# The next pair's second q tile is loaded ahead of the rows of v

### What does this kernel compute?

```python
q_bits = (einsum(q, proj) > 0)            # 6 bits; k_bits the same
mask = q_bucket[:, :, :, None] == k_bucket[:, :, None, :]
scores = where(mask, scale * q @ k.T, -1e9)
attn = softmax(scores)
x = attn @ v                              # heads side by side: 1536 x 512
# then: x = moe(x); out = rational_ffn(x)
```

### What does the change do?

In `refill`, the wait for `pv_done` and the two loads of v, which came first, now stand behind the first of the four tile loads, the one of head 1's q tile. Number, size and target of all transfers are the same. The first pair has no load of v there and keeps its order; six pairs change.

```diff
             def refill(n, par, first, qk):
 
-                if not first:
-                    sp.wait_ge(pv_done, n * T)
-                    load_v(n + 1, 1 - par)
                 for r in range(NTILES):
                     if r >= 2 and not qk:
                         break
                     sp.wait_ge(tile_turned, n * NTILES + r + 1)
                     load_tile(n + 1 + r // 2, (r + 2) % NTILES)
+                    if r == 0 and not first:
+                        sp.wait_ge(pv_done, n * T)
+                        load_v(n + 1, 1 - par)
                 sp.wait_ge(split_done, n + 1)
                 load_first_raw(n + 1)
                 zero_gap(n)
```

### Where does the old version spend its time?

One profiled execution on the slowest core, in us unless ns is written; L12 is line 12 of the kernel. 1 busy time (PEld: TensorE's weight loads), 2 busy tenths in 40 slices (PEclk: granted clock), 3 DMA queues, 4 the chain that ended last, 5 costly groups with the idle time before them and its releaser, 6 DMA issues.

```text
span 949.5 us, 17985 instructions
## 1 busy us (share of the span) xinstructions
PE 916.9 (97%) x5575; PEld 790.2 (83%) x5576; DVE 588.5 (62%) x1249; ACT 496.8 (52%) x889; POOL 453.8 (48%) x365
## 2 busy tenths in 40 slices
PE   5999999999987999999999999999899999999998
PEld 4888888888865888888888888888899999999997
DVE  7889898889887222222222222222699878878776
ACT  4877778778651222222222222222577777877775
POOL 5633353334545645645645454623777463553221
PEclk9999999999998999999999999999999999999999
DMA  7884455353338878867876678835711110110000
GB/s 184 211 231 122 113 146 133 89 148 79 134 123 270 253 215 284 277 220 241 275 233 216 226 219 278 278 98 146 242 45 46 56 45 1 56 44 0 34 1 34
DMA packets 85206, 143.52 MB, mean 151 GB/s; under 512 B 12578, under 2 KB 44578, under 8 KB 84642
## 3 DMA queue, kind: packets, MB, share of 16 engines
q1 hardware_dynamic: 44240, 72.45, 25.3%
q0 software_dynamic: 19328, 54.53, 18.0%
q10 hardware_dynamic: 21586, 15.87, 6.2%
HBM read 122.90 MB, written 19.92 MB: 150 GB/s over the span
## 4 chain that ended last, share of the span: by engine, by line
PE 75%; DVE 13%; issue 4%; ACT 3%; DMA 2%; POOL 1%; SPq 1%; DVEq 0%; ACTq 0%; POOLq 0%
PE ps_s L1227 18%; PE ps_o L1253 17%; PE ps_s L1319 13%; PE ps_t L1304 6%; DVE mx L1450 4%; PE ps_s L1304 4%; PE ps_m L1304 3%; PE ps_s L1238 3%; DMA q_in<-in_q 2%; PE ps_t L1094 2%; PE ps_o L1107 2%; PE ps_s L1085 1%; DVE qm L1440 1%; PE ps_s L1086 1%; DVE km L1443 1%
## 5 line engine op out<-in xcount | busy, mean ns | idle before, releaser
L615 POOL TENSOR_TENSOR w_r<-raw,w_r 128x1024 f32 (+1 forms) x72 | 171.9, 2403 | 103.2 <-DMA raw<-in_moe_w 43.4
L1227 PE MATMUL ps_s<-w_r,xT 128*128 x744 | 180.1, 398 | 2.7 <-DVE xT L1657 2.7
L1253 PE MATMUL ps_o<-w_r,hT 128*128 x720 | 168.6, 390 | 0.0
L1227 PEld LDWEIGHTS ps_s<-w_r,xT 128*128 128x128 f32 x744 | 139.5, 191 | 31.4 <-issue 3.2
L1253 PEld LDWEIGHTS ps_o<-w_r,hT 128*128 128x128 f32 x720 | 135.0, 188 | 27.9
L1702 DVE COPY y_sb<-ps_o 128x512 f32<-128x512 f32 x30 | 20.7, 691 | 196.0 <-PE ps_o L1253 196.0
L1319 PE MATMUL ps_s<-w_r,g_r 128*128 128x512 f32 x549 | 137.3, 394 | 2.2 <-DVE g_r L1789 2.2
L776 POOL TENSOR_TENSOR m<-q,g_r 128x384 f32<-128x384 f32 x64 | 65.9, 1029 | 113.0 <-DVE g_r L1777 112.8
L1319 PEld LDWEIGHTS ps_s<-w_r,g_r 128*128 128x128 f32 x549 | 101.6, 188 | 21.1 <-issue 2.5
L927 ACT ACTIVATE hT<-ps_s 128x1024 fp32r<-128x1024 f32 x30 | 30.8, 1027 | 154.9 <-PE ps_s L1238 154.9
L845 ACT ACTIVATE prob<-ps_s,nb,sc 128x768 f32<-128x768 f32 x96 | 95.1, 991 | 20.4 <-DVE nb L1455 19.9
(11 more groups left out here) (272 smaller groups left out, 1528.4 us busy)
## 6 DMA issues: line engine op xcount, KB each, us to landing
w_r<-in_moe_w POOLq DMA_DIRECT2D x32, 1024.0 KB, 8.4
raw<-in_moe_w SPq DMA_DIRECT2D x56, 512.0 KB, 3.7
q_in<-in_q SPq DMA_DIRECT2D x56, 176.0 KB, 3.5
k_in<-in_k SPq DMA_DIRECT2D x56, 176.0 KB, 4.6
y_slots<-y_sb ACTq DMA_DIRECT2D x31, 256.0 KB, 3.6
xg<-x_slots ACTq DMA_DIRECT2D x118, 64.0 KB, 3.9
raw<-in_moe_w SPq DMA_DIRECT2D x16, 256.0 KB, 3.2
raw<-in_moe_w_in SPq DMA_DIRECT2D x8, 512.0 KB, 4.3
```

The lines of the kernel that those rows point to most:

```text
L615: pool.tensor_tensor(of_chunk(buf, 1, n), raw[:, par, :], of_chunk(buf, 0, n).bitcast(F), ALU.subtract).then_inc(split_done, 1)
L1227: mm = pe.matmul(ps_s[0][:, o * 512:o * 512 + 512], xT[:, par, part, c * P:c * P + P], w_r[:, buf, wpart, col:col + 512], start=(c == 0 an ...
L1253: mm = pe.matmul(y_bank(i), hT_of(i)[:, half, c * P:c * P + P], w_r[:, buf, whalf, col:col + DM], start=(c == 0 and half == 0 and whalf == 0),
```

### How long did it take before?

| | |
|---|---|
| median of 3 runs | 953.57 us (952.98 to 953.82) |
| profiled execution | 951.06 us, span 949.5 us |
| PE busy | 916.9 us, 97% |
| DVE busy | 588.5 us, 62% |
| ACT busy | 496.8 us, 52% |
| POOL busy | 453.8 us, 48% |

### What was expected?

Attention was taken as bound by tight hand-overs between all engines, none with much room. Half of DVE's 2.7 us of waits, 1.35 us, off 953.57 gave about 952.2 us, range 950.4 to 953.9.

### Did it help?

Change in run time: -0.33%.

The kernel after takes 950.5 us (median of 20 runs, 947.92 to 955.45) where the kernel before, run beside it 20 times, takes 953.9 us (950.77 to 956.7). The ratio is 0.9967, 95% interval 0.9957 to 0.9977: 0.33% faster, or 0.23% to 0.43%.

A forecast was written before the change was run, and what follows sets the result against it.

The forecast's parts named there:

- The tile starts 5.0 us earlier, so the wait goes entirely.: Attention stage, second head's q tile: issued at 182.18 instead of 187.15 us, it lands before DVE asks at 192.88.
- I take half: DVE's four waits for q_in, 2.7 us in all: half comes back at the next hand-over, gain 1.35 us.
- 3 us of other idle time: DVE in each attention pair: about 3 us idle besides the wait, PE only 1, so part comes back.
- PE is busy for 31.46 of 32.50 us: Attention pair from 188.5 to 221.0 us: PE has little room and, or POOL's split, is next after the wait.
- The other side: Six pairs: earlier q tile meets transfers in flight, hand-overs worsen, about 0.4 us each, 956.0 us; slower by over 0.2%: 0.07.

The follow-up runs named there:

- the second run of the kernel after: The kernel after the change, unaltered, measured once more against the kernel before: ratio 0.9979 (0.9964 to 0.9995), 2.0 us less.

### Why was the prediction right?

It was forecast at 952.2 us from 953.57, with 950.4 to 953.9 as range; measured were 950.5 us beside 953.9 of the kernel before. The direction and the mechanism were right; the gain was forecast at 1.35 us and came out at 2.5 us in the attention stage, 3.4 by the two medians. The median lies only 0.1 us inside the range, and the most likely class of the forecast, within 0.2% (0.63), was not the one that came (0.33% faster, given 0.30). That the number stayed in the range owes something to luck, because the medians differ by more than the 2.7 us that the whole wait could give. Their interval, 2.2 to 4.1 us, holds both.

**The cause.** The q tile of the next pair's second head was loaded behind two loads of v that nobody needs for a whole pair. It came too late for DVE's turn in four of six pairs, by 0.97, 0.23, 1.20 and 0.26 us, 2.7 us in all. The change puts it ahead; the four waits vanish, and each pair measured from one v issue to the next is shorter by just its own wait (0.91, 0.18, 0.05, -0.03 and 1.17 us in the five that can be so measured). The stage from the first turn of pair 1 to the last values product falls from 228.2 to 225.7 us, by 2.5. Two sets of runs give 0.33% and 0.21% less time (intervals 0.23% to 0.43% and 0.05% to 0.36%), and both intervals hold 2.5 us, 0.26%.

**"The tile starts 5.0 us earlier, so the wait goes entirely."** Right, and more than needed. With the wait for the values product left in front and only v's issue moved behind the tile, the tile was issued 0.9 us earlier, counted from that product, and landed within 4.0 us of issue where it had taken up to 5.5 behind v. DVE waited for no tile, and the stage was 225.7 us long just the same. The tile had been late by at most 1.2 us; v's issue and transfer in front of it were the part that counted.

**"I take half."** This was the term that was mis-sized: 1.35 us for what measured 2.5. I reasoned that DVE has 3 us of other idle time in a pair and PE one, and that another hand-over would take its place. The 3 us were misread: the 2.93 us of that window (32.50 - 29.57) contain the wait of 1.20 us itself, so only 1.7 were other. And no hand-over took the place: DVE's waits for PE's output product went from 5.1 to 5.3 us, those for GpSimd's split stayed at 2.1. Three measurements say that the wait counts nearly whole. Making the tile still later, behind the k tile too, raised DVE's waits by 17.3 us and the stage by 17.4 us. Putting 9.7 us of unused reductions on DVE ahead of that turn made the stage 8.9 us longer. And taking the 2.7 us away gave 2.5. Between 92% and all of it passes through.

Why the idle time elsewhere did not help can be seen behind the turn. DVE goes from it straight into the output block, and PE's next values product waits for that block: for 0.8 us in all before, not at all in the kernel after, for 16.5 us in six places when the tile was later still, and for 5.9 us in six places with the added reductions. So what is late at the turn is late for PE too. That DVE's other idle time, being waits for the same loop of engines, moves along with the delay fits this, but was not tested by itself.

**"PE is busy for 31.46 of 32.50 us."** This number bore more weight than it can. In the fifth pair measured, PE stands at 31.59 us of 32.63 before and 31.19 of 31.46 after, with 293 recorded matmuls and the full clock in both: the whole pair after is shorter than PE's busy time before. In the first pair it is 31.67 of 32.82 and 31.34 of 31.91. So about a third of a vanished wait had been counted as PE's busy time, and a share near 100% is no proof that PE is the limit. It does not stretch without end: with the tile later still, the two pairs that kept the full clock show 32.43 us of 36.74 and 32.01 of 35.51, where they had 32.36 of 33.35 and 31.89 of 32.63 before, so there PE plainly stood idle. The Trainium skill, page "Perfetto Trace Analysis", section "Tensor Engine Instruction (MATMUL, LD_WEIGHTS)", says that the end of such an instruction is estimated and not observed; the numbers of the first and fifth pair agree with it. DVE's busy time, 29.11 and 29.12 us in the first pair, doesn't stretch.

**The other side.** The fear was that an earlier transfer meets others and disturbs the hand-overs. Nothing of it: the two pairs without a wait before kept their length within 0.05 us. Where v stands behind the q tile doesn't matter either: with v issued behind all four tiles, some 15 us later in the first pair measured, the kernel took 0.9971 of the time before and the stage was 225.7 us long.

**What the next wait is worth.** DVE still idles 2.1 us in six places for GpSimd's remainder of the previous tile. With DVE's turn of the k tile moved behind the next output block that wait went, but 4.1 us of waits for PE's output product came, and the stage was 1.0 us longer. That run moved the turn's 0.97 us of work too, so it doesn't say what the wait alone is worth. No variant had a stage shorter than 225.7 us.

### What carries over to other kernels?

In a queue that issues in order, sort loads by when they are needed, not by when they may first start: a load that waits for a semaphore and isn't due for a long time should not stand before one that is free to go and due next. Before halving the value of a wait, look at what its engine does right behind it: if it enters the work on which the other engines wait, count the wait nearly whole (here 2.5 of 2.7 us). A wait that is removed by moving work is not gained by that alone: the moved work may have filled another wait (here 2.1 us went and 4.1 came). And when you add up an engine's other idle time, leave out the wait that you are pricing. To measure 2 us in runs that spread over 5 to 8, measure from event to event inside the traces.

### What did the runs show of the hardware?

The scatter of the runs goes largely with TensorE's granted clock. Over the 20 executions of the kernel after, those with a mean clock of 0.996 took 947.92 and 948.37 us, those with 0.995 took 949.63 to 950.58, and those with 0.989 took 952.73 to 955.45. It is not the whole of it: one run of the kernel before took 955.59 us at 0.996.

Part of this falls near the start, before pair 1. In the second run of the kernel after, the clock was at the lower of its two levels (0.50 of full, 1.2 GHz) from 22 to 28 us, in the first run it stayed at 1.00. First the second run, then the first:

```profile
22.00:24.00 2.00, 2.00 (x9) 1.53 (x8) 1.62 (x6) 0.14 (x1) 1.69 (x1) 0.50 0.84 230
24.00:26.00 2.00, 1.01 (x6) 1.00 (x6) 1.17 (x2) 1.93 (x4) 1.83 (x3) 0.50 0.54 131
26.00:28.00 2.00, 2.00 (x9) 1.81 (x8) 0.14 (x1) 2.00 (x4) 1.33 (x2) 0.50 0.90 237
```

```profile
22.00:24.00 2.00, 1.44 (x10) 1.11 (x10) 1.86 (x5) 1.02 (x2) 1.33 (x1) 1.00 0.64 183
24.00:26.00 2.00, 1.53 (x9) 1.23 (x10) 1.19 (x2) 2.00 (x4) 1.86 (x2) 1.00 0.73 177
26.00:28.00 2.00, 2.00 (x16) 1.91 (x15) 1.57 (x4) 1.67 (x4) 1.84 (x5) 1.00 0.70 184
```

DVE waited there 2.7 us for a scores product, against 0.8, and the first turn of pair 1 came at 52.63 instead of 50.65 us. The kernels are the same; in the 2 us from 18 us on PE had been busy for 0.58 us in the one with the lower clock and 0.94 in the other. The difference of 2.0 us is as large as the gain under study.

When the q tile was made later still, the waits of 2.9 to 3.8 us showed in the clock as well: it averaged 0.95 over three of the five pairs, where it had been 1.00 in all five before. These pairs still grew by their waits alone, within 0.13 us.
